# Four reorderings around the last expert and the last layer of a routed three-stage kernel

**Profiler page.** One profiled execution on the slowest core, in us unless ns is written; L12 is line 12 of the kernel. 1 busy time (PEld: TensorE's weight loads), 2 busy tenths in 40 slices (PEclk: granted clock), 3 DMA queues, 4 the chain that ended last, 5 costly groups with the idle time before them and its releaser, 6 DMA issues.

```text
span 741.7 us, 19264 instructions
## 1 busy us (share of the span) xinstructions
PE 719.9 (97%) x7786; PEld 616.3 (83%) x7795; DVE 465.6 (63%) x1081; ACT 240.5 (32%) x502; POOL 139.7 (19%) x184
## 2 busy tenths in 40 slices
PE   7999999999989999999999999999999999999996
PEld 4688888888875799999999999888887888788885
DVE  3898998989898987977978325623324323343231
ACT  5676767676640222121221113201021010311011
POOL 4633564456510110100101110000001000200002
PEclk9999999999999999999999999999999999999999
DMA  6486668667520733634445577000001000100001
GB/s 142 89 178 164 169 137 187 146 154 169 132 58 23 245 137 126 232 138 143 163 181 170 165 270 276 28 1 1 0 1 57 0 0 0 42 14 0 0 0 57
DMA packets 61794, 77.83 MB, mean 105 GB/s; under 512 B 29648, under 2 KB 45776, under 8 KB 60848
## 3 DMA queue, kind: packets, MB, share of 16 engines
q1 hardware_dynamic: 59248, 69.91, 32.9%
q0 software_dynamic: 2208, 7.21, 3.0%
q10 hardware_dynamic: 288, 0.01, 0.0%
HBM read 64.92 MB, written 6.29 MB: 96 GB/s over the span
## 4 chain that ended last, share of the span: by engine, by line
PE 90%; DVE 4%; POOL 2%; issue 2%; ACT 1%; DVEq 0%; POOLq 0%; ACTq 0%
PE quad_ps L1557 18%; PE quad_ps L1456 11%; PE quad_ps L1444 11%; PE quad_ps L1271 9%; PE score_ps L1540 9%; PE quad_ps L1540 8%; PE score_ps L1254 3%; PE side_ps L1379 3%; PE quad_ps L1238 3%; PE quad_ps L1213 3%; PE side_ps L1254 2%; PE side_ps L1255 2%; PE score_ps L1255 2%; PE quad_ps L1228 2%; PE quad_ps L1280 1%
## 5 line engine op out<-in xcount | busy, mean ns | idle before, releaser
L1557 PE MATMUL quad_ps<-y_s,w_in_s 128*128 128x512 f32 x576 | 137.8, 390 | 2.7 <-DVE y_s L1164 2.0
L1557 PEld LDWEIGHTS quad_ps<-y_s,w_in_s 128*128 128x128 f32 x576 | 107.9, 188 | 26.2 <-DVE y_s L1164 2.8
L1182 DVE TENSOR_TENSOR gate<-quad_ps,sig 128x512 f32<-128x512 f32 x48 | 33.2, 691 | 146.4 <-ACT sig L678 146.4
L552 ACT ACTIVATE att_area<-att_area 128x768 f32<-128x768 f32 x96 | 90.0, 938 | 53.7 <-DVE att_area L877 53.7
L678 ACT ACTIVATE sig<-quad_ps 128x512 f32<-128x512 f32 x48 | 28.7, 598 | 210.6 <-PE quad_ps L1557 210.6
L1444 PE MATMUL quad_ps<-area,experts_w 128*128 128x192 f32 x512 | 92.3, 332 | 1.5 <-ACT area L638 1.2
L1456 PE MATMUL quad_ps<-area,experts_w 128*128 128x192 f32 x512 | 87.2, 328 | 0.0
L1444 PEld LDWEIGHTS quad_ps<-area,experts_w 128*128 128x128 f32 x512 | 82.2, 190 | 2.4 <-ACT area L638 2.4
L1456 PEld LDWEIGHTS quad_ps<-area,experts_w 128*128 128x128 f32 x512 | 82.9, 190 | 0.0
L1540 PE MATMUL score_ps<-w_out_s,gate_s 128*128 128x512 f32 x288 | 72.6, 389 | 0.0
L1540 PE MATMUL quad_ps<-w_out_s,gate_s 128*128 128x512 f32 x288 | 72.6, 389 | 0.0
(11 more groups left out here) (166 smaller groups left out, 1074.2 us busy)
## 6 DMA issues: line engine op xcount, KB each, us to landing
experts_w<-in_moe_w SPq DMA_DIRECT2D x15, 2048.0 KB, 8.7
att_area<-in_v SPq DMA_DIRECT2D x64, 192.0 KB, 3.7
experts_w<-in_moe_w_in SPq DMA_DIRECT2D x8, 512.0 KB, 5.6
w_out_raw<-in_moe_w_out SPq DMA_DIRECT2D x4, 1024.0 KB, 8.6
experts_w<-in_k SPq DMA_DIRECT2D x16, 192.0 KB, 3.4
experts_w<-in_q SPq DMA_DIRECT2D x16, 192.0 KB, 3.9
k_bits<-k_parts SPq DMA_DIRECT2D x16, 192.0 KB, 3.2
x_rows<-att_area SPq DMA_DIRECT2D x8, 384.0 KB, 3.2
```

The lines of the kernel that those rows point to most:

```text
L552: nc.scalar.activation(probs[c % 3], probs[c % 3], ACT.Exp, scale=-1.0, bias=neg_max[:, c:c + 1], accum_out=row_sum[:, c:c + 1]).then_inc( ...
L1182: nc.vector.tensor_tensor(gate[:, :], layer_ps[f % 2][:, 0:GT], sig[:, :], ALU.mult).then_inc(s_mul, 1)
L1557: done = nc.tensor.matmul(layer_ps[f % 2][:, 0:GT], w_in_s[:, a, w_cols], y_s[:, c, b, :], start=(c == 0 and a + b == 0), stop=(c == DC - ...
```

**Old kernel.**

| | before |
|---|---|
| median of the timed runs | 743.65 us |
| the profiled execution: own time, span | 743.49 us, 741.7 us |
| mean granted TensorE clock | 0.996 |
| TensorE matmul busy | 719.9 us (97%) |
| TensorE weight load busy | 616.3 us (83%) |
| VectorE busy | 465.6 us (63%) |
| ScalarE busy | 240.5 us (32%) |
| GpSimd busy | 139.7 us (19%) |
| chain that ended last | TensorE 90%, VectorE 4%, GpSimd 2%, no visible wait 2%, ScalarE 1% |

**Computes.**

```python
def _moe_ref(x, w_gate, w1, w2):                # x 1536x512, w1 8x512x1024, w2 8x1024x512
    ...                                         # tokens go to experts by rank of logit, cap = N // E
    for e in range(E):
        mask = assigned == e
        h = np.maximum(x[mask] @ w1[e], 0.0)
        out[mask] = h @ w2[e]
    return out
def _moe2_ref(x, w_in, w_out):                  # w_in 512x2048, w_out 2048x512
    h = x @ w_in
    g = h * (1.0 / (1.0 + np.exp(-h)))
    return (g @ w_out)
```

**Patch.** Four moves; no arithmetic is added or taken away.

- VectorE, groups 1 and 2 of the last layer: the wait for `s_out` goes behind `low_of_y`.
- TensorE, start of the last layer: it waits for all but one of the copies of the last expert's y; the wait for the last copy goes ahead of chunk f = 1, which uses the bank that this copy empties.
- The rows of the last expert are turned, and copied by ScalarE, ahead of the last chunk of y of the expert before, not behind it.
- The `count` of the last round goes from ahead of hidden chunk 2 to ahead of hidden chunk 0.

```diff
 # ScalarE
                 for c in range(DC if r >= 2 else 0):
+                    if r == E and c == DC - 1:
+                        rows_out(r - 1)
                     expert_out(r - 2, c)
-                rows_out(r - 1)
+                if r < E:
+                    rows_out(r - 1)
 # VectorE
                 if not first:
                     low_of_y(G, bass.ds(GT * G, GT))
+                    dve.wait_ge(s_out, GM * G)
                 else:
                     split_w_out(3)
 ...
             group(0, True)
             with dve.Fori(1, GROUPS, 1) as G:
-                dve.wait_ge(s_out, GM * G)
                 group(G, False)
 # TensorE
+                if not ranked:
+                    count(r)
                 for j in range(F1C - 1):
-                    if not ranked and j == 2:
-                        count(r)
                     hidden(r - 1, j)
 ...
             for c in range(DC):
+                if c == DC - 1:
+                    turn_rows(E - 1, 0)
+                    turn_rows(E - 1, 1)
                 expert_out(E - 2, c)
-            turn_rows(E - 1, 0)
-            turn_rows(E - 1, 1)
 ...
             pe.wait_ge(s_win_split, 2 * PAIRS)
-            pe.wait_ge(s_ec, ESTEPS * E)
+            pe.wait_ge(s_ec, ESTEPS * E - 1)
             with pe.Fori(0, GROUPS, 1) as G:
                 for f in range(F2C):
                     n = F2C * G + f
                     if f >= 2:
                         pe.wait_ge(s_mul, n - 1)
+                    elif f == 1:
+                        pe.wait_ge(s_ec, ESTEPS * E)
```

**Predicted.** TensorE was taken to bound the kernel where the change acts; terms of 2.3, 0.85, 0.8 and 0.5 us sum to about 4.45 us, and 743.65 less that is 739.2 us, range 738.5 to 740.5.

**After the run.** The kernel now needs 0.75% less time.

The changed kernel took 737.89 us (median of four runs, 737.25 to 738.79) beside 743.63 us for the kernel before (four runs, 743.14 to 743.79): a ratio of 0.9925, with a 95% interval of 0.9908 to 0.9942. That is 5.7 us less, with an interval of 4.3 to 6.8 us; the predicted time was 739.2 us, in a range of 738.5 to 740.5.

What follows compares the result with a forecast made beforehand.

Steps and rivals of the forecast that it cites:

- The mechanism: TensorE from 400 us on: its stream sets the end, so waits removed come off the end one for one.
- Group starts: Last layer, two later groups: low rows ready early, next matmul at 646.50 instead of 647.65; 1.15 us, twice, 2.3 us.
- The last layer's start: Wait behind ScalarE's last copy of y: 0.7 us goes, with 0.16 us of overlap, say 0.85 us.
- Turning the last expert's rows: One chunk sooner, it hides the rows' copies behind 2.6 us of matmuls; 0.8 us saved.
- Moving the count: Last round's count fills the other half of the 1.2 us where TensorE idles; 0.5 us saved.
- the last expert's first weights: Rival: fetched about 3 us sooner, they hold up expert 6's second product; about 1 us lost, 740.2 us.
- The clock: Rival over the span: granted 0.996, it falls some 0.6% as TensorE's resting places vanish; 743.6 us, no gain.

**Why the prediction was right in kind and too small.**

The forecast was 4.45 us less, 739.2 us; measured were 5.7 us less, 737.89 us, below the range that I gave.

**The cause.** TensorE's stream set the end, and the change takes away the five waits that this stream had from 400 us on. VectorE's move, the low rows of y written ahead of its wait for the output tiles, is more than half of it: made alone, it shortened the trace by 2.65 us in the two later groups and the time from 743.26 to 741.03 us; undone alone in the changed kernel, it brought both waits of 0.99 us back and 2.64 us of the gain went. With all four moves the trace from the first changed instruction to the last output tiles is 5.03 us shorter, in two profiled executions alike, and that is the change's own worth as far as the traces show. The rest of the first comparison's 5.7 us, 0.61 us in the two traces, lies ahead of any changed code and is luck: timed again, the change gained 4.8 us (738.16 beside 742.92 us).

**The step that failed.** The mechanism held, and the sum was too small. It priced a wait at its idle time and 0.16 us of overlap; against its 4.45 us stand 5.03 us in the traces, and the largest share of the difference, 0.35 us, is in the group starts. Besides, it put at nothing what can differ ahead of the changed code, 0.61 us here, and the range had no room for that.

**Group starts, too small.** I took 1.15 us at each start, the idle time of 0.99 us and an overlap of 0.16 us with the matmul before, 2.3 us together. Measured were 2.65 us. The missing 0.17 us at each start is in the first matmuls behind the wait: the 36 matmuls of a group's first two chunks took 8.49 us before and 8.32 us after. The first matmul behind the wait and its weight load, in the kernel before:

```profile
647.65 0.19 PEld L1557 LDWEIGHTS quad_ps<-y_s,w_in_s 128*128 128x128 f32 x1 [1.41 <-DVE y_s L1164]
647.65 0.50 PE L1557 MATMUL quad_ps<-y_s,w_in_s 128*128 128x512 f32 x1 [0.99 <-DVE y_s L1164]
```

Matmul and load started together, the matmul lasted 499 ns, and the next one started 0.34 us later, where in the changed kernel each lasted 389 ns and they started 0.23 us apart; that is 0.11 us of the 0.17. In the changed kernel the load started at 641.96, 0.22 us ahead of the matmul at 642.18, under the matmul before. The other 0.06 us is spread over the next eleven matmuls, which lasted up to 398 ns; why is open. So a wait cost its idle time, the lost overlap, and a slower restart. The Trainium skill (TensorE: Matmul & The Clock Gate, section "Part 2: What happens when you issue a matmul") says that the next tile's weights load while this tile's matmul runs; the two starts above agree. No run took the weight load apart from the wait, so this share is read from the trace and not isolated.

**The last layer's start, too small.** TensorE waited there for ScalarE's last copy of y. I had 0.7 us of idle time and 0.16 us of overlap, 0.85 us. Letting TensorE start one copy earlier, made alone, saved 1.01 us up to the last layer's first matmul. The records put that matmul only 0.03 us behind the start of the one before it, an overlap of 0.29 us, and I had carried over the 0.16 us between matmuls of one product. But the first group behind it took 0.06 us longer, so about 0.95 us is kept.

**The turning and the count, right.** Turning the last expert's rows one chunk sooner was put at 0.8 us; alone it saved 0.85 us up to the next expert's first matmul, and 0.10 us more in the matmuls behind the wait that went. Moving the count, TensorE's small product that gives each token its place, into the wait for the rows' copies was put at 0.5 us; alone it saved 0.47 us. Neither move can be told from nothing by its timed runs (ratios of 0.9991 and 0.9994, intervals that hold 1), so for these two the traces are the evidence.

**The rivals.** I feared that the last expert's first weights, fetched about 3 us sooner, would hold up the second weights of expert 6. In the trace they were issued 3.9 us sooner, 3.3 us if measured from the turning of expert 6's rows. They did not hold up expert 6: its second weights landed 10.0 us after their issue in both kernels, and with the count moved alone no wait stood ahead of the product that uses them. The load that was moved paid itself: it took 12.3 us instead of 8.8, and still landed 9 us before TensorE needed it. The clock, which might have taken all of the gain, did not: the granted clock in the changed stretch is 1.00 before and after. Windows of the changed kernel (engine busy times with counts, granted clock, share of the DMA engines, GB/s):

```profile
420.00:470.00 50.00, 49.84 (x337) 49.03 (x336) 18.23 (x33) 13.79 (x35) 2.26 (x3) 1.00 0.66 231
470.00:520.00 50.00, 50.00 (x222) 41.41 (x221) 19.91 (x31) 6.00 (x11) 0.00 (x0) 1.00 0.00 1
...
620.00:670.00 50.00, 50.00 (x222) 41.44 (x221) 19.25 (x32) 9.85 (x17) 3.88 (x4) 1.00 0.06 21
```

TensorE is busy through all of the last layer's windows. The lower mean over the span, 0.993, comes from elsewhere: the first 50 us had 0.97 after and 1.00 before. Behind TensorE's last matmul the clock fell in both kernels, to 0.6.

**The range.** With every term right the sum would have been 5.03 us and the time 738.6 us, inside the range, and the measured median still outside. I had taken the scatter from three runs of the kernel before that lay within 0.2 us. Of its later runs, 31 lay between 742.27 and 746.87 us and twelve between 742.09 and 744.4; ten runs of the changed kernel lay between 737.25 and 739.54. In the traces the scatter comes from ahead of the changed code: the turning of expert 6's rows started at 423.04 us in one trace of the changed kernel and at 424.68 in another, and that of expert 0's rows, far ahead of it, anywhere from 247.5 to 249.5 us in all eight traces. A second place where it arises is the turning of expert 3's rows. TensorE waits there, 1.04 us in the trace before, 0.37 and 1.05 us in the two of the change, 0.46, 1.17 and 1.07 us with one move alone, and 0.13 us, too short for the view, with the count moved alone and with VectorE's move undone. The view names no releaser, but in all eight traces the turning starts 0.09 to 0.10 us after the second of the two gathers of these rows has landed, so it waits for them. The 0.67 us between 1.04 and 0.37 covers the 0.61 us by which the traces of the first comparison exceeded the change's own worth.

**What to carry to other kernels.**

When an engine that sets the end waits, the wait's price is the difference between two starts of its work, with and without the wait, and not the idle time in the row: here 1.32 us for 0.99 us of idle time. An operand that is written long before it is needed should not stand behind a wait that only its neighbour in the stream needs; look at what each wait in an engine's order protects, and put the work that it doesn't protect ahead of it. And a change of half a per cent is best read from the stretch of the trace that it touches: it repeated to 0.01 us in the two traces of the changed kernel, and a stretch that a run left alone repeated to within 0.1 us, while whole runs of the kernel before differed by 4.8 us.

**What the runs showed of the hardware.**

Behind a wait of about 1 us, at a granted clock of 1.00, TensorE's first matmul of 512 columns was recorded with 499 ns instead of 389 ns, the next one started 0.34 us behind it instead of 0.23, and the first 36 took 0.17 us longer. Behind the 0.69 us wait ahead of the last expert, 64 matmuls of 192 columns took 10.50 us from start to start where without the wait they took 10.40; the difference is all at the first, which lasted 430 ns instead of 326.

The landing of gathered rows varied while nothing that issues them had changed: the median time from issue to landing of expert 3's two gathers was 4.6 us in the trace before, 4.3 and 4.6 us in the two traces of the changed kernel, and 4.1 to 4.7 us in the others. TensorE's wait at the turning of these rows went with it: 0.13 us in both traces with 4.1 us, 0.37 and 0.46 us at 4.3, 1.04 to 1.07 us at 4.6, and 1.17 us at 4.7.

When the 2 MB load of the last expert's first weights was issued 2.65 us behind the load of expert 6's second weights instead of 5.99 us, the earlier load still landed after 10.0 us, and the later one after 12.3 us instead of 8.8.
